# A fused attention and MLP kernel: the load of r and k with its slots outermost in memory

### Which function is being tuned?

```python
def _attn_ref(r, k, v, w, u):
    state = np.zeros((B, H, D, D))
    for t in range(S):
        kt, vt, rt = (k[:, :, t], v[:, :, t], r[:, :, t])
        cur = np.einsum('bhd,bhe->bhde', u[None] * kt, vt)
        y[:, :, t] = np.einsum('bhd,bhde->bhe', rt, state + cur)
        state = w[None, :, :, None] * state + np.einsum('bhd,bhe->bhde', kt, vt)
    return y

def _moe_ref(x, domain_probs, w1, w2):
    p = domain_probs / (domain_probs.sum(-1, keepdims=True) + 1e-09)
    for e in range(4):
        out += p[:, e:e + 1] * (np.maximum(x @ w1[e], 0.0) @ w2[e])
    return out

def _moe2_ref(x, w_in, w_out):
    h = x @ w_in
    return (h * np.cos(h)) @ w_out
```

### What does the change do?

In memory a group was laid out partition by partition, with the five slots of a partition side by side: one row of 10 KB for each partition. Now it is laid out slot by slot, with 128 rows of 2 KB in each; the load reads five rows for each partition, from places 256 KB apart, and writes the same bytes to the same places on chip. Bytes, number of loads, waits and all the rest stay as they are. The laying out in memory is done ahead of the launch and isn't timed.

```diff
@@ load_rk, on SyncE
-                sp.dma_start(rk[q % 2][:, :, :], rk_groups[4 * c + q, :, :, :]).then_inc(rk_in[q % 2], 16)
+                sp.dma_start(rk[q % 2][:, :, :], rk_groups[4 * c + q, :, :, :].rearrange("s p t -> p s t")
+                             ).then_inc(rk_in[q % 2], 16)
@@ kernel, arrays laid out on the host
     rk_groups = np.stack([by_time(k), by_time(r), by_channel(k)], axis=3)
-    rk_groups = np.concatenate([rk_groups, by_head_and_time(r)], axis=3).reshape(NC * Q, 128, 5, TB)
+    rk_groups = np.concatenate([rk_groups, by_head_and_time(r)], axis=3).reshape(NC * Q, 128, 5, TB).swapaxes(1, 2)
```

### What did one profiled run look like?

The page is one execution under the profiler, slowest core; times in us unless marked ns, Lnnn a source line. Parts: engine busy times, 40 slices in busy tenths (PEclk is TensorE's granted clock), DMA queues, the critical chain, the costliest instruction groups (busy, mean ns, idle before and its releaser), DMA issues.

```text
span 1391.7 us, 25779 instructions
## 1 busy us (share of the span) xinstructions
PE 1362.7 (98%) x9558; PEld 1136.8 (82%) x9558; DVE 839.1 (60%) x1115; ACT 568.5 (41%) x1043; POOL 397.7 (29%) x303
## 2 busy tenths in 40 slices
PE   7999979999999999999999999999999999999998
PEld 5899868888888888888888888888878888888886
DVE  7799954534433333443333334434799899899887
ACT  4566652211111111112112111122577777777775
POOL 7688862101101101101001011011254344344333
PEclk9899999999999999999999999999999999999999
DMA  5566631110111101101101101111001000000011
GB/s 208 206 251 244 242 127 46 38 38 16 38 46 37 39 15 38 38 15 41 42 15 38 38 15 38 38 23 57 3 8 37 0 23 23 0 23 0 23 46 68
DMA packets 24120, 79.38 MB, mean 57 GB/s; under 512 B 3984, under 2 KB 4112, under 8 KB 21008
## 3 DMA queue, kind: packets, MB, share of 16 engines
q1 hardware_dynamic: 23936, 78.88, 16.8%
q10 hardware_dynamic: 144, 0.00, 0.0%
HBM read 69.38 MB, written 4.77 MB: 53 GB/s over the span
## 4 chain that ended last, share of the span: by engine, by line
PE 74%; issue 11%; POOL 7%; DVE 4%; DMA 3%; ACT 1%; POOLq 0%; SPq 0%; DVEq 0%; ACTq 0%
PE ps L1040 34%; PE ps L1050 33%; POOL h_lo L441 3%; DMA rk<-rk_groups 3%; PE ps L949 2%; POOL r_sc L386 2%; PE ps L988 2%; POOL w_split L405 1%; DVE h_ang L864 1%; DVE h_ang L868 1%; PE ps L1017 1%; PE ps L1009 1%; DVE ang_tmp L861 1%; PE ps L977 0%; DVE h_ang L857 0%
## 5 line engine op out<-in xcount | busy, mean ns | idle before, releaser
L1040 PE MATMUL ps<-x_hi,w_split 128*128 (+1 forms) x1728 | 581.0, 391 | 4.6 <-DVE x_lo L772 2.7
L1050 PE MATMUL ps<-h_hi,w_split 128*128 128x512 f32 x1728 | 580.4, 390 | 3.8 <-POOL h_lo L441 3.5
L787 DVE SCALAR_TENSOR_TENSOR h_lo<-ps,h_hi 128x512 fp32r<-128x512 f32 x192 | 132.8, 692 | 472.7 <-ACT h_hi L579 472.7
L1050 PEld LDWEIGHTS ps<-h_hi,w_split 128*128 128x128 f32 x1728 | 324.4, 188 | 76.6 <-POOL h_lo L441 9.2
L1040 PEld LDWEIGHTS ps<-x_hi,w_split 128*128 128x128 f32 x1728 | 326.0, 189 | 73.2 <-issue 2.9
L579 ACT ACTIVATE h_hi<-ps 128x512 fp32r<-128x512 f32 x192 | 114.9, 598 | 621.5 <-PE ps L1040 621.5
L1040 PE MATMUL ps<-x_lo,w_split 128*128 (+1 forms) x864 | 337.4, 391 | 0.0
L1050 PE MATMUL ps<-h_lo,w_split 128*128 128x512 f32 x864 | 336.3, 389 | 0.0
L405 POOL TENSOR_TENSOR w_split<-w_raw,w_split 128x512 f32 (+1 forms) x72 | 103.3, 1438 | 689.8 <-ACT w_split L532 689.7
L441 POOL TENSOR_TENSOR h_lo<-h_ang,h_hi 128x512 fp32r<-128x512 f32 x96 | 127.5, 1328 | 257.2 <-ACT h_hi L603 257.2
L1040 PEld LDWEIGHTS ps<-x_lo,w_split 128*128 128x128 f32 x864 | 162.9, 189 | 33.9
(11 more groups left out here) (75 smaller groups left out, 969.0 us busy)
## 6 DMA issues: line engine op xcount, KB each, us to landing
rk<-rk_groups SPq DMA_DIRECT2D x24, 1280.0 KB, 5.5
p_bc<-p_rows SPq DMA_DIRECT2D x48, 256.0 KB, 3.3
w_raw<-w_up SPq DMA_DIRECT2D x12, 768.0 KB, 5.0
w_raw<-w_dn SPq DMA_DIRECT2D x12, 768.0 KB, 5.4
vv<-v_groups SPq DMA_DIRECT2D x24, 256.0 KB, 4.7
out<-acc SPq DMA_DIRECT2D x5, 768.0 KB, 3.8
x_lo<-y_sb SPq DMA_DIRECT2D x36, 96.0 KB, 3.8
x_lo<-y_sb SPq DMA_DIRECT2D x12, 64.0 KB, 3.4
```

Source lines behind the costliest of these rows:

```text
L787: nc.vector.scalar_tensor_tensor(h_lo[k % HB][:, :], ps[:, k % 2, :], 0.0, h_hi[k % HB][:, :].bitcast(F32), ALU.max, ALU.subtract).then_in ...
L1040: last = nc.tensor.matmul(ps[:, k % 2, :], up(parity, w, i, k % FT), x[:, i, ds(col, TB)], start=i == 0 and n == 0, stop=i == KT - 1 and n ...
L1050: last = nc.tensor.matmul(ps_acc[half][:, m, :], down(parity, w, ft, m), h[k % HB][:, :], start=ft == 0 and n == 0, stop=ft == FT - 1 and ...
```

### What were the times without the change?

| | |
|---|---|
| Time, median of 3 | 1391.35 us (1388.79 to 1392.34) |
| Profiled execution: its own time, span | 1393.57 us, 1391.7 us |
| TensorE matmul busy | 1362.7 us (98%) |
| VectorE, ScalarE, GpSimd busy | 839.1, 568.5, 397.7 us |
| Queue of the loads: packets, MB, share of 16 DMA engines | 23936, 78.88, 16.8% |
| Loads of rk: count, size, median time to landing | 24, 1280 KB, 5.5 us |

### Did it help?

Change in run time: +0.67%.

The kernel takes 1400.14 us (median of 6, 1397.97 to 1404.41) against 1391.45 us before (median of 6, 1388.79 to 1394.28): a ratio of 1.0067, with a 95% interval of 1.0046 to 1.0088. By the medians it is slower by 8.7 us; the ratio goes by the means, 1400.5 and 1391.2 us. Its profiled execution took 1397.97 us against 1393.57 us, so the two traces compared here lie only 4.4 us apart: the lowest time of the kernel after stands against a high one of the kernel before.

What follows compares the result with a forecast made beforehand. The prediction took rk loads on the attention stage's chain of waits as what the change delays, with the MLPs' other 1200 us unchanged. 8 loads times 0.4 us added 3 us, giving 1394 us, range 1389 to 1403 us.

Steps and rivals of the forecast that it cites:

- The mechanism: Attention stage, first 190 us: rk loads on the chain of waits, each landing later by d; 8 x 0.4 = 3 us.
- the count: Attention stage: loads' worth of delay that the kernel pays, at least 6 and at most 20 of d; 8 taken.
- d: Attention stage: how much later one rk load lands with 2 KB rows; about 0.3 us plus 0.1 us, 0.4 us.
- 20 (GpSimd's waits): Attention stage: upper bound of 20 d, if each of GpSimd's 20 waits for the load grows by d and nothing absorbs it.
- 0.3 us for the bytes at a lower rate: One rk load: its bytes take 3.52 us at the output store's 372 GB/s against 3.19 us at 411 GB/s.
- 0.1 us for more rows: One rk load: an estimate added to its landing for five times as many descriptors.
- The way named to a larger loss: rk loads: a cost for each row when reading; d at 1 us and 12 loads give 1403 us; chance of slower 0.36.
- The rival that fell: rk loads: short rows fill DMA engines sooner and more evenly, landing 0.5 us earlier; 8 loads give 1387 us; chance of faster 0.12.

### Why the kernel became slower, and the prediction with it

**Main cause.** The loads of r and k land 1.0 us later with 2 KB rows than with 10 KB rows (a median of 6.5 us against 5.5 us from issue to landing), and in the attention stage the engines wait for them: GpSimd's wait for the load grew from 28.7 to 35.7 us, VectorE's from 0.4 to 9.4 us, and TensorE's for the r that GpSimd scales from 4.8 to 12.3 us. Where both traces run at full clock, one of the 24 groups takes 7.51 us where it took 7.15 us, and the kernel took 8.7 us more. Cutting the load into short rows is enough for it: with 2 KB rows that lay next to each other in memory a load landed after 6.4 us and the kernel took 1400.8 us, nearly the same. But there the first row started 0.4 us later than in the kernel before, where in the changed kernel it is 0.1 us, so a part of the changed kernel's cost may still be that its rows lie 256 KB apart.

**Of what the microsecond consists.** With the loads of v and the moves of y left out, a load landed after 5.4 us with 10 KB rows and after 6.0 us with 2 KB rows, and the kernels took 1392.8 and 1398.1 us. So 0.6 us, and 5.3 us of the kernel's 8.7, are the short rows' own, their distance included; the other 0.4 us came only with the other transfers there. In the full kernels 0.1 to 0.5 MB of those transfers was moved ahead of the landing of a load before the change, and 0.4 MB after it. That this is what costs the 0.4 us was argued from the bytes and not shown: a load that lands later also lets more of them in, and with 5 KB rows 0.3 MB got in, with the landing 0.2 us later and the time unchanged.

**The mechanism was right, and the count held, in part by luck.** The prediction took loads on the chain of waits times a delay d for each. It took 8 loads' worth, a choice between 6 (one load in four, as seen once; the whole chain before does hold 6 between 50 and 180 us) and 20 (GpSimd's waits). The runs give 8.7 us for 1.0 us, and 5.3 us for 0.6 us: 8.7 and 8.8. With 1 KB rows it was 6.3 us for 0.8 us, or 7.9; with 5 KB rows nothing for 0.2 us. Nothing in the profile before gave the 8, and 6 or 12 would have been as well founded. That the rest of the 24 loads took the delay up in their slack follows from the count and wasn't looked at load by load.

**The term that was mis-sized is d: 0.4 us forecast, 1.0 us measured.** It was made of 0.3 us for the bytes at a lower rate and 0.1 us for more rows. The rate, taken from a store of 2 KB rows, gave too much, not too little: in the records of single rows in the traces a 10 KB row starts 381 ns after the one ahead of it and a 2 KB row 80 ns, so the 8 rows or 40 rows of one engine take 3.05 or 3.20 us, 0.15 us apart where 0.33 us had been worked out. The Trainium skill, in "DMA: Bandwidth & Descriptors", section "Why small descriptors are slow (HBM only)", gives a fixed cost of about 3 cycles for each packet beside one cycle for 32 bytes; at its 850 MHz an estimate from that page is 380 and 79 ns a row, and the traces agree with 381 and 80 ns. In the pair without other traffic the first row starts only 0.08 us later (0.96 and 1.04 us after the issue). What was missed is the rest: about 0.35 us of the own cost (0.6 less 0.15 and 0.08), and the 0.4 us with the other transfers. The records show where most of the 0.35 us lies: nine tenths of the rows were in after 4.70 us with 10 KB rows and 4.92 us with 2 KB rows, 0.2 us apart, but the last row after 5.06 and 5.58 us, 0.5 us apart (medians of the 7th to the 24th load of that pair). The prediction judged by the rate in the middle of a transfer; the landing waits for the last row. With the measured d, 8 times 1.0 us on 1391.4 us gives 1399.4 us, and 1400.1 us was measured.

**The verdict of the forecast.** 1394 us was forecast, with 1389 to 1403 us, which held the result; "within 0.3%" was called likeliest and slower by more came out, at +0.67%. The way named to a larger loss, a cost for each row when reading, pointed the right way, but is not one for each row: with 1 KB rows the kernel took 1399.6 us and a load landed after 6.3 us.

**The rival that fell.** The other way was that short rows fill the engines sooner and land earlier. Alone on the engines, a tenth of the rows was in after 2.2 us with either length and half of them after 3.4 us with 10 KB and 3.6 us with 2 KB rows, and the load of 2 KB rows landed later.

**What stays open.** Why the cost appears between 256 rows (5.7 us) and 640 rows (6.5 us) and grows no more by 1280 (6.3 us), why the last tenth of short rows is late, and how much the 256 KB between the rows adds. A kernel with the full work in which the other transfers wait for the load wasn't run, and none with 2 KB rows side by side and a quick issue.

### What carries over to other kernels?

Where a double-buffered load is on the chain of waits, judge a change of its row length by its time from issue to landing, not by the DMA engines' busy share: here the share rose by 0.3 points of the span and the landing by 18%. What the delay costs is less than the number of loads times the delay, for some have slack; here it was about 9 loads' worth of 24. To see it in a trace, compare the time of one group over a stretch at the same granted clock, not the sums of waits: here 0.36 us a group gave 8.6 us for the kernel, where the two traces lay only 4.4 us apart. Keep rows as long as the layout allows, but the last factor of two may be free: 5 KB rows ran as fast as 10 KB rows.

### What did the runs show of the hardware?

- For one load of 1.31 MB in 10 KB, 5 KB, 2 KB and 1 KB rows the time to landing was 5.5, 5.7, 6.5 and 6.3 us: a step, and not a line in the number of rows.
- With other transfers issued some 2 us behind it, a load of 2 KB rows lost 0.4 us more than one of 10 KB rows did; alone on the engines the two were 0.6 us apart, with others 1.0 us.
- With 2 KB rows 64 bytes apart the issue instruction took 636 ns and the first row started 1.42 us after the issue, against 395 ns and 1.06 us with the slots outermost; the load landed after 6.4 and 6.5 us all the same, and the kernel times agree within the intervals.
- Alone on the engines, rows of 2 KB and of 10 KB followed one another at nearly the same rate (80 ns and 381 ns on one engine, 0.15 us apart over a load), and 0.3 us of the 0.6 us between the landings came with the last tenth of the rows.
